# Identity products in TensorE's waits before the first unit, and a later start of one GpSimd step

**Profile.** The page is one execution under the profiler, slowest core; times in us unless marked ns, Lnnn a source line. Parts: engine busy times, 40 slices in busy tenths (PEclk is TensorE's granted clock), DMA queues, the critical chain, the costliest instruction groups (busy, mean ns, idle before and its releaser), DMA issues.

```text
span 954.0 us, 23987 instructions
## 1 busy us (share of the span) xinstructions
PE 909.0 (95%) x10536; PEld 844.5 (89%) x10536; DVE 527.3 (55%) x956; ACT 392.8 (41%) x766; POOL 148.2 (16%) x151
## 2 busy tenths in 40 slices
PE   0679799999999999999999999999999999999998
PEld 0669699999999999999999999998888888888887
DVE  6655688866867767767767764464212221312222
ACT  1323365555544644645544544574222222222212
POOL 2320403403403404305205100000000000000000
PEclk9969899999999999999999999999999999999999
DMA  9930570160160250250340200512010102000000
GB/s 269 238 110 34 171 106 3 26 127 2 27 126 2 51 102 2 61 92 2 80 73 2 52 3 1 190 68 92 1 67 1 66 1 67 1 34 1 34 1 33
DMA packets 115831, 57.64 MB, mean 60 GB/s; under 512 B 92432, under 2 KB 111120, under 8 KB 115216
## 3 DMA queue, kind: packets, MB, share of 16 engines
q1 hardware_dynamic: 115728, 56.11, 24.6%
HBM read 45.09 MB, written 11.01 MB: 59 GB/s over the span
## 4 chain that ended last, share of the span: by engine, by line
PE 92%; DVE 5%; DMA 1%; issue 1%; ACT 1%; SPq 0%; DVEq 0%; ACTq 0%
PE bank L1076 17%; PE bank L1078 15%; PE bank L1077 15%; PE bank L1314 10%; PE bank L1313 10%; PE bank L1312 10%; PE bank L1014 4%; PE bank L1025 2%; PE bank L1051 2%; PE bank L1057 1%; PE bank L1038 1%; PE bank L983 1%; PE bank L988 1%; DMA first_q<-in_q_dram 1%; PE bank L993 1%; PE bank L1071 1%
## 5 line engine op out<-in xcount | busy, mean ns | idle before, releaser
L1282 DVE TENSOR_TENSOR product<-bank,a_copy 128x512 f32<-128x512 f32 x48 | 33.2, 692 | 221.1 <-PE bank L1314 221.1
L1076 PE MATMUL bank<-x_hi,w_in_hi 128*128 128x384 f32 x384 | 135.5, 353 | 0.5 <-DVE x_lo L897 0.5
L1076 PE MATMUL bank<-g_hi,w_out_hi 128*128 128x384 f32 x384 | 133.7, 348 | 0.3 <-DVE g_lo L908 0.3
L1078 PE MATMUL bank<-x_hi,w_in_lo 128*128 128x384 f32 x384 | 129.2, 337 | 0.0
L1077 PE MATMUL bank<-x_lo,w_in_hi 128*128 128x384 f32 x384 | 129.1, 336 | 0.0
L1078 PE MATMUL bank<-g_hi,w_out_lo 128*128 128x384 f32 x384 | 128.8, 335 | 0.0
L1077 PE MATMUL bank<-g_lo,w_out_hi 128*128 128x384 f32 x384 | 128.6, 335 | 0.0
L654 ACT ACTIVATE g_hi<-gated 128x384 fp32r<-128x384 f32 x128 | 67.2, 525 | 128.2 <-DVE gated L903 128.1
L1314 PE MATMUL bank<-y_hi,w_lo 128*128 128x512 f32 x288 | 112.8, 392 | 0.0
L1313 PE MATMUL bank<-y_lo,w_hi 128*128 128x512 f32 x288 | 112.7, 391 | 0.0
L1312 PE MATMUL bank<-y_hi,w_hi 128*128 128x512 f32 x288 | 112.0, 389 | 0.0
(11 more groups left out here) (113 smaller groups left out, 1697.5 us busy)
## 6 DMA issues: line engine op xcount, KB each, us to landing
v_leaf<-in_v_dram SPq DMA_DIRECT2D x8, 576.0 KB, 6.3
v_rows<-in_v_dram SPq DMA_DIRECT2D x64, 72.0 KB, 2.7
middle<-middle_out SPq DMA_DIRECT2D x8, 576.0 KB, 3.3
w_rows<-in_moe_w_dram SPq DMA_DIRECT2D x8, 512.0 KB, 10.4
f_leaf<-in_f_logit_dram SPq DMA_DIRECT2D x28, 144.0 KB, 3.9
k_leaf<-in_k_dram SPq DMA_DIRECT2D x28, 144.0 KB, 4.6
q_leaf<-in_q_dram SPq DMA_DIRECT2D x28, 144.0 KB, 4.4
out_dram<-out_rows SPq DMA_DIRECT2D x5, 768.0 KB, 4.0
```

Of the source, the lines that this page charges most:

```text
L1076: nc.tensor.matmul(o, w[0], b[0], start=first, stop=False)
L1078: return nc.tensor.matmul(o, w[1], b[0], start=False, stop=last_)
```

**Starting point.**

| what | value |
|---|---|
| time, median of 3 runs (lowest to highest) | 956.05 us (955.44 to 956.9) |
| the profiled execution's own time, and its span | 955.9 us, 954.0 us |
| TensorE busy | 909.0 us, 95% |
| VectorE, ScalarE, GpSimd busy | 527.3, 392.8, 148.2 us |
| mean granted clock | 0.983 |
| share of TensorE in the chain that ended last | 92% |
| first product of the first network | 117.42 us after the start |
| GpSimd's four products of unit 1 (L531) | 56.65 to 61.86 us |
| VectorE scales q (L816, 112x768) after levels 1 and 2 | 0.95 us at 51.40, 1.74 us at 60.93 |
| VectorE's low part of w_in (L391, 128x1024) | 1.83 us at 59.17, 1.23 us at 69.81 |
| level 2's products end, level 3's begin | 56.5, 62.93 us |

**Task.**

```python
def _attn_ref(q, k, v, f_logit):                 # (4, 8, 768, 48) each
    f = 1.0 / (1.0 + np.exp(-f_logit))
    for t in range(S):
        state = f[:, :, t, :, None] * state + np.einsum('bhd,bhe->bhde', k[:, :, t], v[:, :, t])
        y[:, :, t] = np.einsum('bhd,bhde->bhe', q[:, :, t], state)

def _moe_ref(x, w_in, w_out):                    # 3072 tokens, 384 -> 2048 -> 384
    h = x @ w_in
    g = np.where(h >= 1, h, np.where(h <= -1, 0.0, (h + 1) ** 2 / 4))
    return g @ w_out

def _moe2_ref(x, w1, w2, w3, w_out):             # 384 -> 1024 -> 1024 -> 384
    return (((x @ w1) * (x @ w2)) @ w3) @ w_out
```

**Change tried.** TensorE gets a helper that multiplies the 128x128 identity with itself into a bank that nobody reads. It is called n times in five places ahead of a wait: 40 times before the first turn, 12 times each before the second turn and the first join, 9 times before unit 0's level 1, 20 times before its level 3. Apart from that, GpSimd's score0 of unit 1 waits until unit 0's q has been scaled for the last time.

```diff
+BEFORE_TURN, BEFORE_JOIN, BEFORE_LEVEL = {0: 40, 1: 12}, 12, (0, 9, 0, 20)
...
                     wait(pool, "leaf_tr", u - 1, KD)
+                    if u == STAGED:
+                        wait(pool, "q_next", u - 1, LEVELS)
                     for j in range(LEAF):
...
                 bank = bank_of(u, grp)
+                if u == 0 and kind == "level":
+                    keep_running(BEFORE_LEVEL[n])
                 wait_bank(pe, u, grp)
...
             def turn(t):
 
+                keep_running(BEFORE_TURN.get(t, 0))
                 pe.wait_ge(w3_in[t % 4], 16 * (t // 4 + 1))
...
                 if t == 0:
+                    if part == 0:
+                        keep_running(BEFORE_JOIN)
                     pe.wait_ge(wl_lo, T2 // 2 * (part + 1) // JOIN_PARTS)
...
+            def keep_running(n):
+
+                for _ in range(n):
+                    nc.tensor.matmul(y_acc[2][:, 0:P], ident[:], ident[:], start=True, stop=True)
```

**Forecast.** TensorE never stops from about 120 us, so only time off the prologue's chain counts. Gains of 4, 1.3, 2.5 and 1.4 us sum to 9.2, less half a microsecond: 947.3 us, range 944.0 to 951.5.

**After the run.** The edit saved 0.92% of the run time.

The changed kernel took 946.61 us (946.08 to 947.25, 4 runs), the kernel before beside it 955.75 us: a ratio of 0.9908 with a 95% interval of 0.9892 to 0.9924, or 8.8 us less. The profiled execution took 946.5 us with a span of 944.6 us; TensorE is busy for 924.0 us, of which the identity products are 25.7.

The account below looks back on a forecast made before the run.

Parts of the forecast that it names:

- The first joins and transposes: At 30 us, 12 slow joins and the slow transposes give back about 2.5 us at the full pace.
- The slow joins after level 0, and level 1: After level 0, the 6 slow joins and level 1 (2.00 against 1.60 us) give 1.3 us.
- GpSimd off VectorE's stretch: Before level 3, GpSimd's later start shortens two VectorE steps, L816 and L391, taking 1.4 us off the chain.
- The stretch behind level 3: From 62.9 to 75.4 us, 24 joins give 3.6 us, two krow groups about 0.7 each; net 4 us.
- the masked copy: Behind level 3, the first krow group must wait for VectorE's masked copy at 66.4 us, costing about 1 us.
- The deduction of half a microsecond: Taken off the 9.2 us sum for transfers and VectorE steps that do not move along.
- the products fit their waits: Before levels 1 and 3: 9 products cost 1.2 to 2.2 us in 3.2, 20 cost 2.6 to 4.9 in about 5.
- The strongest argument for a slower kernel: At the head, 40 slow products take 19 us, pass w3's arrival; the 20 overrun: about 959 us; chance of slower 0.03.

**Why the prediction was right.**

The main cause of the 8.8 us is TensorE's clock. Idle stretches of 3 to 16 us before the first unit let it fall to 0.50 or kept it at the low pace; work behind them then ran at half pace on a chain that TensorE sets. With identity products in these waits, the work behind them ran at the full pace. In the traces the end moved by 9.4 us. At the second turn after level 0 (a turn is the transposing of a block of w3) the changed kernel is 10.0 us ahead: 7.9 are pace, 0.6 an earlier first join (a join multiplies w3 with the last w_out), 1.5 VectorE freed from GpSimd. Later 0.8 are lost again. The forecast was 947.3 us, the time 946.61. The runs bear it out: without the products at the head the kernel is 5.8 us slower, without the 20 before level 3 (the last of four groups of attention products) 3.3 us, and in both traces work behind the wait ran at 0.50.

- The first joins and transposes, at the low pace before (one product per 0.32 us): 2.5 us forecast, level 0 came 2.64 us earlier. The size was right in the trace, its make-up only in part: the twelve joins gave 1.8 us (4.00 to 2.18), the transposes behind them 0.25, and 0.6 came from a first join that began at 29.62 instead of 30.22 us, which the sum did not have. VectorE had made w_last's low part earlier, since the second turn's transposes took 1.16 instead of 1.94 us and VectorE's step on q_leaf ahead of it 1.88 instead of 2.50. Taken out alone, the products at the head cost 5.8 us (952.32 us, ratio 0.9969 against 0.9908), so their worth in medians was undersized: the trace without them shows a stop of 1.75 us in the middle of level 2, a fallen clock behind it, and filling products that ran slow past their wait. How often it occurs without them is not shown; it also stood in two traces that had them (0.8 and 1.2 us), and even the fastest execution without them, 950.53 us, lost more than forecast. So part of the 5.8 us stays unexplained.
- The slow joins after level 0, and level 1: 1.3 us forecast, 1.54 in the trace. No gain in the time is shown for it alone: GpSimd's later start with 9 products before level 1 and no others took 955.77 us, ratio 0.9999, and GpSimd's later start alone 953.26 us, 0.9987. In the traces level 1 to level 2 took 5.37 instead of 6.93 us, and a stop of 1.63 us followed.
- GpSimd off VectorE's stretch: 1.4 us forecast from L816 (1.74 to 0.95 us) and L391 (1.83 to 1.23). Level 3 gained 1.51 us on level 2. GpSimd's later start alone brought 1.2 us (0.9987, interval 0.9973 to 1.0001); put back to the early start inside the whole, 2.1 us were lost (0.9930, interval 0.9917 to 0.9944). The mechanism and the size fit the trace; the times alone hardly separate it from nothing.
- The stretch behind level 3: 4 us net forecast, including 1 us lost to the masked copy. The trace gives 10.00 - 5.69 = 4.3 us, and the new wait for the copy is 0.9 us. This term was read from one execution in which the slow clock lasted 12.5 us of work. With the 20 products taken out it lasted 4.4 us in the profiled execution, the stretch took only 0.6 us more than with them, and the median loss was 3.3 us (949.46 us, executions from 947.1 to 953.4). So its median size is nearer 3 us, and it differs from one execution to the next.
- The deduction of half a microsecond for steps that do not move along: 0.77 us were lost between the transposes of y and the first network (13.96 to 14.73 us). The guess at transfers and VectorE was wrong; it was the clock, at 0.50 from about 97 us on where before it fell at 110. The group of y products took 1.88 us (98.82 to 100.7) instead of 1.11 (108.83 to 109.94), and that is the whole 0.77. With more products in those waits the same way took 13.23 us and the kernel 944.47 us (ratio 0.9891, interval 0.9875 to 0.9907, which overlaps the changed kernel's).
- That the products fit their waits: eight 128-column transposes took 1.04 us fast and 1.94 us slow; 20 products took 4.66 us, 0.233 us each, at the upper end of what was allowed. The strongest argument for a slower kernel was that 40 slow products at the head would run past the arrival of w3 and delay all. It was right that a true product costs about twice a transpose (0.233 against 0.13 us), but not in the rest: the 40 were through after 11.66 us, at 14.5 us, before w3 came at 16.5 us, because the pace doubled among them. Only the 12 before the join ran partly slow (4.28 us) and ended about 0.3 us late. Twice as many before level 3 cost 3.5 us, so the limit is real.

That the total came within 0.7 us of the forecast is in part luck. The terms were sized from one execution, and the median worth of two of them differs: the head's products more than forecast, those before level 3 less.

The parts do not add up singly. Taken out one at a time, head, level 3 and GpSimd's wait cost 5.8, 3.3 and 2.1 us, 11.2 in all, more than the whole; added to the kernel before, the 20 products alone bring 1.4 us (ratio 0.9985, interval 0.9975 to 0.9995) and GpSimd's wait alone 1.2, which is not separated from nothing. The traces suggest why: a wait that is filled pays only as far as the clock is up when it begins and stays up behind it. With the 20 alone, 2.0 us of the wait stayed open and the clock fell during level 3.

**What to carry to other kernels.**

Look for stretches in which TensorE is busy without a gap at a granted clock of 0.50, right behind a wait: that is the price of the wait beyond its length, and filling the wait with products that nobody reads takes it back, if TensorE is the chain there. Here 20 products left 0.6 us of a wait of 5.2 us open. 5 or 0 products in it lost 3 us, 14 left 1.9 us open and the clock fell in both traces, 40 ran over and lost 3.5. Judge such a change by a handful of executions, since one trace may show the dearest or the cheapest case.

**What the runs showed of the hardware that was not expected.**

The length of the slow stretch is not a property of the kernel. After an idle stretch of 5.0 to 6.5 us before level 3, TensorE worked at 0.50 for 12.5 us in the trace of before, 3.9 us with GpSimd's later start alone, and 4.4 us with the 20 products taken out. The kernel before itself suggests that this varies by chance and not by the edit. Of the 56 executions measured beside the experiments, 25 took 953.2 to 955.0 us at a mean granted clock of 0.985 or 0.986, and 31 took 955.0 to 957.8 us at 0.982 to 0.984. A difference of 0.003 in the mean is, by estimate, 0.003 x 953 / 0.5 = 5.7 us more at 0.50. The profiled one, 955.9 us at 0.983, is of the longer kind, and the terms of the forecast were read from it. Against the two kinds the changed kernel's 946.6 us are some 7 and some 9 to 10 us; the 8.8 us are a mixture. The Trainium skill says the like of starting kernels (TensorE: Matmul & The Clock Gate, "What's actually happening"): the number of slow products is "run-variable" for one kernel. The spread of these executions agrees, in the middle of a kernel.

The clock column can hide the low pace at the start. In the kernel before it read 1.00 from 30 to 34 us while 384-column products started every 0.32 us; in the changed kernel, at the same 1.00, they started every 0.18 us. Only from about 48 us on did it follow the pace.

GpSimd slowed some of VectorE's steps and not others. While it multiplied (56.65 to 61.86 us) two VectorE steps that read both tensors from SBUF took 1.83 and 1.74 instead of 1.23 and 0.95 us; L920, which reads one from PSUM, took 1.28 us for two as without it. The Trainium skill (GPSIMD Engine Reference, 1. Specifications) names contention with VectorE's instructions with two SBUF inputs; the trace agrees.

TensorE can stop inside a group that needs no semaphore. The stop in level 2 stood behind the 7th of 96 products in four traces (0.78, 1.21, 1.63, 1.75 us), and behind the 25th in the trace of GpSimd's later start alone, where it was 0.24 us. The difference is 18, just the 18 matrix instructions of the 9 products before level 1, which that kernel lacks. Taking out the first 40 products, 80 matrix instructions, moved it by 80: in that trace the 88th product of level 2 started 0.23 us after the 87th, and its neighbours follow one another within 0.02 us. Taking out all 64 at the head, 128 instructions, left it behind the 7th. Counted from the start of the execution, each stop in level 2 lies behind 341 or 469 matrix products, 128 apart, and the second stop of the kernel with 40 products before level 3 lies another 89 + 4 + 35 = 128 behind its first. So the stop belongs to a place in the instruction stream, not to data, and such places lie 128 products apart here, which with their 128 weight loads are 256 instructions.

What TensorE waits for there is code, as the transfers show. The profile of the kernel before counts 83 instruction transfers of 1.36 MB in all, and the traces have them as single packets of 16,384 bytes. Each of these seven stops ended 1.2 to 1.5 us after such a packet had landed (at 53.05 us, for instance, with the stop ending at 54.46). In the changed kernel, which has no stop, the packet landed at 48.03 us and the same place was passed at 50.2; in all six traces that pass this place in level 2 without a stop it had landed 1.9 to 2.6 us before. The Trainium skill (Runtime: NRT & Kernel Launch, Terms) says that an engine's instruction memory is refilled in blocks of 16 KiB; the size agrees. Why the packet sometimes comes late is open. That the full DMA engines delay it is only argued: the one run that thinned out the transfers met no stop, but neither did its counterpart.
